# A gated linear attention beside two channel mixes: thirteen smaller attention steps in place of ten, each moved up by one place

### Which function is being tuned?

```python
for t in range(S):                                    # attention, state 48 x 48 for each head
    state = alpha[:, :, t, :, None] * state + einsum('bhd,bhe->bhde', k[:, :, t], v[:, :, t])
    y[:, :, t] = einsum('bhd,bhde->bhe', q[:, :, t], state)
x_prev = x shifted by one token                       # channel mix 1, x = y by token
xk = mu_k * x + (1 - mu_k) * x_prev;  xr = mu_r * x + (1 - mu_r) * x_prev
x1 = sigmoid(xr @ w_r) * (maximum(xk @ w_k, 0)**2 @ w_v)       # 384 -> 1024 -> 384
h = (x1^T @ U) @ V                                    # token mix, 768 -> 32 -> 768
u = x1 + h^T
out = u + maximum(u @ w_ch1, 0) @ w_ch2               # channel mix 2, 384 -> 1536 -> 384
```

### Which lines change?

The attention of a unit has thirteen steps in place of ten: `levels` gives a step of its own to the doubling of level 0 and to the taking out of level two. The lists are new: the first step of units 2 to 7 stands before the gate's products instead of before f = 0, `low_two` before f = 1 instead of f = 2, the next levels before f = 3, 4 and 6, the top level before the last `add`; `turn_k` and `end_chunks` of an even unit stand inside the token mix (before the first three products with V, and after them), those of an odd one before f = 1 and f = 2 of `mlp`. The last step stands before f = 4 of `mlp` for an even unit (it stood before f = 5) and before f = 6 for an odd one, as it did.

In the first unit VectorE doubles each group as soon as its decay product is there, ahead of taking out the scores. Unit 1's diagonal is written to `hps` and stands between `own_chunks(0)` and `from_states(0)`; its `low_two` stands before the gate's products, its last step before f = 7 as it did. VectorE makes the four low parts of w_k and w_v that GpSimd made: one after the diagonal step of unit 1, three before the first `mix`. v has two buffers of its own, and both its loads stand together. The states lie in the first part of K instead of the last.

```diff
-        vt = sb("vt", [P, NC, 2, D])
+        vt = [sb(f"vt{g}", [P, NC, 2, D]) for g in range(2)]
...
         def bank(n, lev, e):
+            if n == 1 and lev == 0:
+                return hps[e]
...
             def load_v(n, g):
-                if g == 0:
-                    ge(sp, s_y, 3 * n)
-                elif n > 0:
-                    sp.wait_ge(s_kx, kx_count(n) + 2)
+                ge(sp, s_y, 3 * n)
...
             move_split(0)
-            load_v(1, 0)
+            for g in range(2):
+                load_v(1, g)
...
@@ tensor, levels(n)
-                    if g == 0:
-                        ge(pe, s_x, n)
-                        if n == 1:
-                            pe.wait_ge(s_xe, 2)
+                    if g == 0 and n > 1:
+                        pe.wait_ge(s_x, n)
...
                 yield
-
+                yield
+                if n == 1:
+                    pe.wait_ge(s_x, 1)
+                    pe.wait_ge(s_xe, 2)
...
@@ tensor, main
-            run(attention(0))
+            run(levels(0))
+            turn_k(0)
+            end_chunks(0)
+            own_chunks(0)
             steps = attention(1)
             step = stepper(steps)
-            step(START)
+            step(1)
+            from_states(0)
+            step(1)
             channel_mix(0, 0, step, FIRST)
...
@@ vector, levels(n)
                     nc.vector.tensor_tensor(k_even, k_even, t_odd, ALU.mult).then_inc(s_Ke[g], 1)
-                for g in range(2):
-                    keep(n, 0, g)
-                    double(n, 0, g)
+                    if opens(n):
+                        double(n, 0, g)
+                for e in range(2):
+                    keep(n, 0, e)
+                yield
+                if not opens(n):
+                    for g in range(2):
+                        double(n, 0, g)
                 yield
...
                     keep(n, 1, g)
+                yield
                 for e in range(2):
                     kept(dve, n, 1, e)
                     keep(n, 2, e)
...
@@ vector, attend_first
-                for _ in end_states(0):
-                    pass
+                run(end_states(0))
+                next(other)
+                low(NR)
...
                 next(other)
+                for n in (NR + NK, NR + 1, NR + NK + 1):
+                    low(n)
...
@@ gpsimd, main
-            for n in (*range(NR + 1), NR + NK, NR + 1, NR + NK + 1):
+            for n in range(NR):
                 low(n)
...
-FIRST = [0, 1, 1, 1, 2, 1, 1, 1, 1, 0]
-BESIDE1 = [0, 1, 0, 1, 0, 1, 0, 1, 0, 1]
-BESIDE_T = [0, 1, 0, 1, 0]
-BESIDE2 = [0, 0, 1, 1, 0, 1, 0, 0, 0, 0, 0, 0]
-BESIDE0 = [0, 1, 0, 1, 0, 1, 0, 1, 0, 1]
-BESIDE3 = [1, 0, 1, 1, 1, 0, 1, 0, 0, 0, 0, 0]
-
-HIGHS = [0, 0, 1, 1, 1, 1, 1, 1, 0, 0]
-LOWS = [0, 1, 1, 1, 1, 0, 0, 2, 2, 2]
-LAST = [1, 1, 1, 1, 1, 1, 0, 0, 0, 0]
-START = 1
+FIRST = [1, 1, 1, 1, 1, 1, 1, 3, 1, 0]
+BESIDE1 = [1, 1, 1, 1, 1, 1, 0, 1, 0, 1]
+BESIDE_T = [0, 1, 1, 0, 0]
+BESIDE2 = [0, 1, 1, 0, 1, 0, 0, 0, 0, 0, 0, 0]
+BESIDE0 = [1, 1, 1, 1, 1, 1, 0, 1, 0, 1]
+BESIDE3 = [0, 1, 1, 1, 1, 0, 1, 0, 0, 0, 0, 0]
+
+HIGHS = [0, 0, 0, 1, 1, 1, 1, 1, 1, 0, 0, 0, 0]
+LOWS = [0, 0, 0, 0, 1, 1, 1, 1, 2, 0, 0, 0, 4]
+LAST = [0, 0, 0, 1, 1, 1, 1, 2, 0, 0, 0, 0, 0]
```

More of the change, by code:

```diff
@@ L124, in build @@
             T: object
-            vt: list
             def Q(self):
@@ L139, in state @@
             def state(self):
-                return self.K()[:, NC * HP:].rearrange("p (m i d) -> p m i d", m=NP, i=NT - 1)
+                return self.K()[:, 0:NP * (NT - 1) * D].rearrange("p (m i d) -> p m i d", m=NP, i=NT - 1)
             def y_split(self):
                 return self.T[0:HR, 0:HT]
-        def by_chunk(ap):
-            return ap.rearrange("p (c e d) -> p c e d", c=NC, e=2)
-        units = [
-            Unit(QK, T, [vt[:], by_chunk(x1_flat[:, HC * DM:HC * DM + NC * HP])]),
-            Unit(QK_2, T_2, [vt[:], by_chunk(QK_2[:, 2 * S:2 * S + NC * HP])]),
-            Unit(QK, T, [vt[:], by_chunk(QK[:, 2 * S:2 * S + NC * HP])]),
-        ]
+        units = [Unit(QK, T), Unit(QK_2, T_2), Unit(QK, T)]
         def unit(n):
@@ L266, in wk_low @@
         def wk_low(eng, i):
-            if i < 2:
-                eng.wait_ge(s_plo, NR + 2 * i + 1)
-            else:
-                eng.wait_ge(s_vlo, 2 * i - 3)
+            eng.wait_ge(s_vlo, 2 * i + 1)
         def wv_low(eng, i):
-            if i < 2:
-                eng.wait_ge(s_plo, NR + 2 * i + 2)
-            else:
-                eng.wait_ge(s_vlo, 2 * i - 2)
+            eng.wait_ge(s_vlo, 2 * i + 2)
         def mask_at(lev):
@@ L344, in load_v @@
             def load_v(n, g):
-                if g == 0:
-                    ge(sp, s_y, 3 * n)
-                elif n > 0:
-                    sp.wait_ge(s_kx, kx_count(n) + 2)
-                sp.dma_start(unit(n).vt[g].rearrange("p c e d -> p (c e d)"), v[n // 2, n % 2, g]).then_inc(s_ldv[g], 16)
+                ge(sp, s_y, 3 * n)
+                sp.dma_start(vt[g].rearrange("p c e d -> p (c e d)"), v[n // 2, n % 2, g]).then_inc(s_ldv[g], 16)
             def move_split(n):
@@ L422, in _ @@
             load_unit(2)
-            load_v(1, 1)
             move_split(1)
-            load_v(2, 0)
+            for g in range(2):
+                load_v(2, g)
             load_part(w2w, w_ch2, 0, F2 // 3, s_w2[2])
             for n in range(2, 2 * NB):
-                load_v(n, 1)
                 move_split(n)
@@ L431, in _ @@
                     load_unit(n + 1)
-                    load_v(n + 1, 0)
+                    for g in range(2):
+                        load_v(n + 1, g)
                 store((n - 2) // 2, n % 2)
@@ L550, in end_chunks @@
                                 mm = pe.matmul(ds_block(n, c, z)[e * HS:e * HS + D, m * D:(m + 1) * D],
-                                               u.k_tok()[keys, m * HC + c, e, :], u.vt[g][keys, h * HC + c, e, :],
+                                               u.k_tok()[keys, m * HC + c, e, :], vt[g][keys, h * HC + c, e, :],
                                                start=True, stop=True)
@@ L571, in own_chunks @@
                         for e in range(2):
-                            mm = pe.matmul(y_by_half[e * HS:e * HS + D, y, z, :], unit(n).vt[g][keys, h * HC + c, e, :],
+                            mm = pe.matmul(y_by_half[e * HS:e * HS + D, y, z, :], vt[g][keys, h * HC + c, e, :],
                                            Pm[keys, y, e, :], start=(y, z) in ((0, 0), (0, 1), (NP, 1)), stop=False)
@@ L675, in channel_mix @@
                     if first and f % 2 == 0:
+                        if f == 0:
+                            kept(pe, 1, 0, 1)
                         wk_low(pe, f // 2)
@@ L739, in mlp @@
                     if f == 0 and half == 0:
-                        pe.wait_ge(s_vlo, 2 * NK - 4 + 2 * N1)
+                        pe.wait_ge(s_vlo, 2 * NK + 2 * N1)
                     if f >= 2:
@@ L795, in levels @@
             def levels(n):
-                for _ in range(LV - 1):
+                for _ in range(LV + 1):
                     yield
@@ L988, in _ @@
             step = stepper(steps)
-            step(START)
+            step(2)
             mix(0, 0, 0)
@@ L1361, in _ @@
             run(attention(0))
-            for n in (*range(NR + 1), NR + NK, NR + 1, NR + NK + 1):
+            for n in range(NR):
                 low(n)
-            pool.wait_ge(s_plo, NR + 4)
+            pool.wait_ge(s_plo, NR)
             pool.wait_ge(s_vst, 2)
```

### Where does the old version spend its time?

How to read it: one execution, slowest core, us unless ns; L and a number is a source line. 1 busy time by engine, 2 the same in 40 slices (tenths; PEclk the granted TensorE clock), 3 DMA queues, 4 the chain that set the end, 5 groups by cost and what they waited for, 6 DMA issues and landing times.

```text
span 816.3 us, 22436 instructions
## 1 busy us (share of the span) xinstructions
PE 739.9 (91%) x10120; PEld 695.4 (85%) x10120; DVE 433.1 (53%) x744; ACT 254.5 (31%) x501; POOL 66.6 (8%) x127
## 2 busy tenths in 40 slices
PE   3747978989989999899989999899998999989998
PEld 3636877869989899878989899787998899969998
DVE  4768676773376615756177525666167624341222
ACT  1414544242322324223341324213242324321111
POOL 3521100110011000100001000110001100000000
PEclk9999997999999999999999999999999999998999
DMA  8738010000500014000500005000320000000000
GB/s 232 215 113 239 18 63 1 2 16 4 140 31 2 17 45 127 2 2 16 141 31 3 16 9 163 2 2 16 100 72 2 3 18 29 7 1 1 1 30 29
DMA packets 17647, 39.97 MB, mean 49 GB/s; under 512 B 2800, under 2 KB 8560, under 8 KB 17552
## 3 DMA queue, kind: packets, MB, share of 16 engines
q1 hardware_dynamic: 17456, 38.48, 16.1%
q10 hardware_dynamic: 96, 0.07, 0.0%
HBM read 32.64 MB, written 4.72 MB: 46 GB/s over the span
## 4 chain that ended last, share of the span: by engine, by line
PE 76%; DVE 18%; issue 3%; DMA 1%; ACT 1%; SPq 1%; DVEq 0%; ACTq 0%
PE acc L612 12%; PE acc L613 11%; PE acc L614 11%; PE hps L612 9%; PE hps L613 8%; PE hps L614 8%; PE aps L445 5%; DVE QK L1056 4%; PE aps L590 2%; PE hps L700 2%; DVE QK L1051 2%; DVE Pm L1040 2%; DVE Pm L1044 2%; PE aps L572 1%; DVE QK L1109 1%
## 5 line engine op out<-in xcount | busy, mean ns | idle before, releaser
L1234 DVE SCALAR_TENSOR_TENSOR hid_l<-hps,hid_h 128x384 fp32r<-128x384 f32 x96 | 53.5, 557 | 201.9 <-ACT hid_h L940 201.8
L940 ACT ACTIVATE hid_h<-hps 128x384 fp32r<-128x384 f32 x96 | 47.2, 491 | 191.7 <-PE hps L614 191.5
L612 PE MATMUL hps<-in_h,w_h 128*128 128x384 f32 x288 | 99.9, 347 | 0.7 <-DVE in_l L1211 0.5
L613 PE MATMUL hps<-in_l,w_h 128*128 128x384 f32 x288 | 97.9, 340 | 0.0
L614 PE MATMUL hps<-in_h,w_l 128*128 128x384 f32 x288 | 97.8, 340 | 0.0
L612 PE MATMUL acc<-w_h,hid_h 128*128 128x384 f32 x288 | 96.8, 336 | 0.9 <-DVE hid_l L1234 0.9
L613 PE MATMUL acc<-w_l,hid_h 128*128 128x384 f32 x288 | 96.7, 336 | 0.0
L614 PE MATMUL acc<-w_h,hid_l 128*128 128x384 f32 x288 | 96.3, 335 | 0.0
L1056 DVE TENSOR_TENSOR QK<-QK,T 112x768 f32<-112x768 f32 x80 | 77.1, 972 | 28.2 <-PE aps L445 14.7
L906 ACT ACTIVATE tmp<-hps 128x384 f32<-128x384 f32 x64 | 31.5, 492 | 180.5 <-PE hps L614 145.4
L612 PE MATMUL acc<-wv_h,hid_h 128*128 128x384 f32 x192 | 68.9, 359 | 18.8 <-DVE hid_l L1189 18.8
(11 more groups left out here) (131 smaller groups left out, 1324.4 us busy)
## 6 DMA issues: line engine op xcount, KB each, us to landing
QK<-in_k SPq DMA_DIRECT2D x16, 336.0 KB, 4.4
QK<-in_q SPq DMA_DIRECT2D x16, 336.0 KB, 5.0
T<-in_alpha SPq DMA_DIRECT2D x16, 336.0 KB, 7.6
raw<-in_w_ch SPq DMA_DIRECT2D x6, 768.0 KB, 7.0
out<-x SPq DMA_DIRECT2D x24, 192.0 KB, 1.9
QK<-in_q_odd SPq DMA_DIRECT2D x16, 168.0 KB, 6.4
vt<-in_v SPq DMA_DIRECT2D x8, 288.0 KB, 7.7
QK<-in_v SPq DMA_DIRECT2D x7, 288.0 KB, 2.8
```

Of the source, the lines that this page charges most:

```text
L612: pe.matmul(o, a[0], b[0], start=first, stop=False)
L613: pe.matmul(o, a[0], b[1], start=False, stop=False)
L940: nc.scalar.activation(hid[0][:, f % 2, :], hps[f % 2][:, 0:HT], ACT.Relu).then_inc(s_rel2, 1)
L1234: nc.vector.scalar_tensor_tensor(out=hid[1][:, f % 2, :], in0=hps[f % 2][:, 0:HT], scalar=0.0, in1=hid[0][:, f % 2, :].bitcast(F32), op0=A ...
```

### How long did it take before?

| | |
|---|---|
| Time, median of 3 runs | 816.36 us (816.33 to 819.11) |
| Profiled execution, its own time | 818.05 us |
| Its span (first to last instruction) | 816.3 us |
| TensorE matmul busy | 739.9 us (91%) |
| TensorE weight load busy (beside the matmuls) | 695.4 us (85%) |
| VectorE busy | 433.1 us (53%) |
| ScalarE busy | 254.5 us (31%) |
| GpSimd busy | 66.6 us (8%) |
| HBM read, written | 32.64 MB, 4.72 MB |

### What happened to the run time?

Run time went down by 3.5%.

The changed kernel takes 788.99 us (median of 4 runs, 785.79 to 789.49) where the kernel before takes 816.35 beside it (815.85 to 819.11): a ratio of 0.965 with an interval of 0.9617 to 0.9683. Forecast were 792.0 us, in 783 to 804. The profiled execution has its own time of 788.76 us. Medians and ratios are of the fast executions alone: one execution of experiment 7 (796.29 us) and one of the kernel before (935.48 us), over 1.5% slower than the fastest of their kernel, are left out.

What follows compares the result with a forecast made beforehand. It took TensorE's waits, in the start's chain and the later stretches, plus the clock lost behind them, as the bound. Terms -7.2 - 3.9 - 5.0 - 8.0 - 2.0 + 1.7 = -24.4 gave 792.0 us, range 783 to 804.

Steps and rivals of the forecast that it cites:

- A: Start to the first gate product: state chain free of GpSimd, gate at 56.3 for 63.50 us, -7.2.
- D: Stretches beside units 4 and 6: fewer waits and one cold stretch gone, 4.0 us each, -8.0.
- F: Clock allowance: the new waits of about 1.2 us bring one cold stretch back, +1.7.
- E: Units 3, 5 and 7: waits 3.2 before, 3.1 after; one cold stretch gone in unit 3; -2.0 us.
- the last half: Final half, without attention: forecast unchanged, 0.
- B: Rest of the first half, first gate product to `own_chunks(1)`: 41.8 us where it took 45.7, -3.9.
- C: Second half and unit 2: diagonal fills a wait, the 3.1 wait and its cold 1.7 go, -5.0 us.
- The rule weighed: VectorE and GpSimd shut each other out; a second meeting in `mix` would add 0.8 us in five stages: 796.0.
- rival (1): The wait only moves: inserted step stretches `mix` by 0.8 us, `hidden` waits 2.0, clock falls as before; 801, chance 0.17.
- At nothing: Changes counted as costing nothing: earlier v loads, the place of the states, the last half.
- Rival (4): Slower than before: with a step at nearly every f VectorE becomes the bound; 825 us, chance 0.03.
- Rival (5): Reordering does nothing, old waits return elsewhere and only A and B stay; 805 us, chance 0.08.

Runs made afterwards that it cites:

- experiment 7: Changed kernel with three of the four low parts that VectorE took over put behind later steps (f = 0, 1, 2): 787.55 us.
- experiment 4: Changed kernel with unit 0's first doubling behind the taking out of the scores again: 790.75 us.
- experiment 3: Changed kernel with the top level of units 3, 5, 7 before f = 0 of `mlp` again: 785.67 us.
- the repeat: The changed kernel itself measured once more, nothing altered: 789.77 us.
- experiment 6: Changed kernel with `end_chunks` of units 2, 4, 6 before f = 2 of `mlp` again and the last step before f = 5: 792.04 us.
- experiment 5: Changed kernel with the low and high parts of w2 that stand before the last add beside unit 2 spread over more steps: 791.67 us.
- experiment 1: Changed kernel with the four low parts of w_k and w_v back on GpSimd: 791.28 us.
- experiment 2: Changed kernel with the first step of units 2 to 7 before f = 0 again instead of before the gate: 797.23 us.
- experiment 8: Changed kernel with the edits of experiment 3, experiment 5 and experiment 7 together: 785.29 us.
- experiment 9: Changed kernel with 64 empty instructions at the head of TensorE's program: 788.59 us.
- experiment 10: Kernel before with only v in two buffers of its own, both loads together, and the states in the first part of K: 816.61 us, ratio 0.9998.

### Why the prediction came out as it did

The sum was -24.4, the span fell by 29.3 and the median by 27.4 (816.35 to 788.99). The difference of 4.9 is made of A (4.2 more), D to F (3.8 more, nearly all in E), the last half (2.8 more), less what B (1.5) and C (4.4) fell short. So 10.8 us of misses to one side stand against 5.9 to the other, and that the sum came within 3 us is in part luck. The waits went where the working had them go; the sizes of A and E, and pauses and the clock in B and C, did not come as forecast.

**A, -11.35 for -7.2.** The lifted wait is as forecast. VectorE in the changed kernel, in time order:

```profile
35.48 0.36 DVE L1111 TENSOR_TENSOR QK<-QK,T_end 112x192 f32<-112x192 f32 x1
...
38.99 0.35 DVE L1114 TENSOR_TENSOR carry<-carry,acc 112x192 f32<-112x192 f32 x1
...
47.74 0.95 DVE L1261 TENSOR_TENSOR wv_l<-raw_v,wv_h 128x768 fp32r<-128x768 f32 x1
```

All state products take 0.36 and the states end at 39.34 (near 41 forecast). From the result to the first sum of `mix` it is 7.37 (7.3 forecast), so the whole miss of 4.2 lies ahead of the result, ready at 42.98 and not 47.2. The step that failed is "I take 0.5 off for the earlier doubling of level 0": `turn_k` began 2.46 earlier, 1.35 of it by the doubling (experiment 4), and `own_chunks(0)`, with 0.80 in place of 1.62 on "issue" and its second half in 0.92 and not 1.6, ended at 38.0 where I had 41.6. So `from_states` started at 41.4 and not 44.4 (3.0). The other 1.2 is its pace. TensorE in the changed kernel:

```profile
41.39 2.45 PE L577 MATMUL aps<-QK 48*48 48x64 f32 x79
...
47.22 2.84 PE L441 MATMUL aps<-QK 48*64 48x64 f32 x96 [3.38 <-DVE QK L1047]
...
52.15 0.69 PE L600 MATMUL acc<-wr_h,in_h 128*128 128x384 f32 x1 [2.10 <-DVE in_l L1165]
```

2.45 us for 79 products where 80 took 4.50, so the result was ready 1.6 behind their start and not 2.8. That part does not come with the change: experiment 3 took 2.45 too, the repeat and experiment 6 took 3.1 to 3.2, experiments 4 and 5 3.9 and 4.1, and 1, 2, 7, 8 and 9 4.50 to 4.57 (granted 0.50 in experiments 7 and 8). `low_two` ran at the lower clock in 2.84 (2.9 forecast) and stands in the gap, as forecast.

One bound of A was wrong, and it changes what A teaches. "If the state chain still met GpSimd, 3.8": experiment 1 has that meeting, with its full price, and still gained 9.3 (54.23 for 63.50). Its state chain began 3.0 earlier than before (34.93 for 37.94), and from the result to the gate it took 6.5 where 12.8 were needed before (47.69 to 54.23; 50.72 to 63.50). So most of A is the new order of the steps of units 0 and 1; keeping GpSimd off the state chain, with VectorE making the low parts, adds 2.1 at the gate, and part of that is the pace of `from_states` (4.50 in experiment 1).

**B, -2.4 for -3.9.** `own_chunks(1)` came 42.9 after the first gate product, where 41.8 were forecast and 45.7 measured before. The first step is right: `hidden` of f = 0 began at 62.22, 10.07 behind the gate (10.3 forecast). What the working did not have is in this row of TensorE, which no row of before foretold:

```profile
71.88 1.13 PE L430 MATMUL aps<-QK 48*64 48x32 f32 x63 [2.14 <-issue]
```

The wait of 2.36 for VectorE at this level is gone as forecast, and 2.14 with nothing to wait for stand there. But it is not this pause alone that the term was missed by. The repeat runs through this level product and comes to `own_chunks(1)` 43.4 behind its gate, because its clock was at 1.2 GHz from 63.4 to 70.2, as the level product before it shows (1.60 at the full clock):

```profile
64.57 2.79 PE L430 MATMUL aps<-QK 48*64 48x32 f32 x96
```

Over the eleven profiles, with the pause (2.0 to 3.1 us) alone it is 42.9 and 43.2, with a stretch at 1.2 GHz alone 43.4, 43.4 and 44.9, with both 44.8 to 46.9. So the turn-by-turn working was, if anything, 1.0 too long (an estimate, 42.9 - 2.1 = 40.8 for 41.8); the step that failed is that it put no pause and no lower clock into the turns. Why one or the other comes is open.

**C, +0.96 for -3.4.** The wait of 3.1 went as forecast, but the stall of 1.97 and the 10 us at 1.2 GHz behind it took it all back. Where it does not occur, with the same order of products (experiment 4), the stretch is 98.71: 4.9 less than before and 1.5 more than forecast. The cost, as an estimate, is the difference, 104.59 - 98.71 = 5.9 us. No step of the working had it. The kernel before has two pauses of this kind, in unit 0 (1.59 at 19.27 and 1.62 at 40.34), and none over 0.9 us beside the dense products.

**D, E and F, -13.7 for -9.9.** Units 4 and 6 came at -4.2 and -3.9 for -4.0 each. The stretch at the lower clock that F put back is there, once, beside unit 7 (620.2 to 623.6); it comes there in three of the eleven profiles (5 and 7 besides), and the repeat, without it, took 87.46 for 89.13. The term that was mis-sized is E: "waits before 3.2, after 3.1". Units 3, 5 and 7 each gained 1.0 to 1.4 more than that. Idle TensorE in the stretch beside unit 5 fell from 3.9 (92.06 - 88.17) to 2.6 (88.82 - 86.22), by 1.3 and not 0.1. Of this 0.6 is the 0.57 before `hidden` for 1.2; the other 0.7 are small waits of before that I had not counted among the 3.2.

**The rule weighed.** The two K products took 1.02 in place of the 1.88 of the earlier trace rows, and the meeting went to the low part behind them: 1.04 at 304.61, 0.56 at 307.55. The Trainium skill (SBUF — State Buffer, "Who interferes with whom") has it that two SBUF inputs on VectorE and a GpSimd read shut each other out, and this row (GpSimd's decay products stand from 303.38 to 305.24) and experiment 1 agree with it. For how long they do so the measurement decides: the 5.29 of the earlier trace rows, and the 5.25 of experiment 1, last through three of GpSimd's back-to-back instructions of 1.8 us, not through one. Here the meeting cost 0.5 a unit, not 0.8, and not in addition to the first meeting but instead of it, which is why rival (1) did not come.

**The last half, -2.8 for 0.** It runs the same instructions. The profiled execution of before had 6.8 us at 1.2 GHz, from 733.1 to 739.9, 3.4 us lost, and that of the changed kernel none. That is luck and no effect of the change: all ten other profiles with the changed lists have such a stretch and take 122.7 to 124.1 for the last half. Without it the gain of the span would be nearer to the medians' 27.4 than 29.3 is.

**At nothing.** The v loads and the place of the states: shown by experiment 10. Rival (4), VectorE as the bound, did not come: busy for 54 to 57% of a stretch beside units 2 to 7, it makes the square's low part in time but for 2 waits, 1.7 us together. Rival (5), that only A and B stay, is out by the 13.7 of units 3 to 7 and by experiment 2, in which one step in its old place brings waits of 8.3 back.

### What carries over to other kernels?

Place a helper step where the main engine would wait anyway, and look at what the step holds up on the other engines: the diagonal before the gate was worth 6 us of waits (8 in the medians), the same kind of move at the end of the channel mix cost 1.6 in each odd unit. When a dense stream is cut at many places, price the waits in the trace at each cut, and take the clock behind them as a cost with a chance, since it follows waits of 2 us in some cases only. A meeting of VectorE and GpSimd is paid by whoever stands on the path, so move work off GpSimd only until VectorE's own queue is what the path waits for (here 5.5 us saved in the state chain, 2.1 of them left at the gate).

### What was not expected of the hardware?

- TensorE stood for 1.25 to 3.08 us in the middle of 96 small matmuls with nothing in the profile to wait for. At the sums of unit 2 (six profiles) it went on 2.25 to 2.6 us after a packet of its own instructions had started. The 92 products ahead of that pause took 1.28 us, 14 ns each.
- A stall of about 2 us in the token mix was followed by 6.8 or 10.2 us at 1.2 GHz and one of 1.25 by none, where waits of 2.26 us behind the gate were followed by 3.4 or by none.
- The 80 products of `from_states` took 4.50 us in the kernel before at a granted clock that the profile gives as 1.00; in the changed kernels 79 of them took 2.45 at 1.00 and 4.57 at 0.50. The rows settle which to believe: in the kernel before `low_two` took 2.90 us for 96 products at 13.98 and 1.64 at 70.63, and the first clock record of its trace is a rise at 67.5, in the changed kernel one at 36.5. So the 1.00 of a stretch ahead of the first record, as in the first of the earlier trace rows, is no measurement; these products ran at the lower clock.
- The first state product beside GpSimd's low parts took 5.29 us (5.25 in experiment 1), through three of its back-to-back instructions of 1.8 us; the second, beside V's low part, took 1.45 (1.46).
